# Who sends the zero fills in the first tiles of an attention, expert and feed-forward kernel

## The edit

The six fills of `x_sorted` go from SyncE to GpSimd, which sends them behind score products 1, 2, 3, 5, 6 and 8, between the weight quarters that follow products 4, 7, 9 and 11. SyncE drops the two `y_sorted` fills behind the loads of tiles 2 and 3 (counted from 0); every later fill moves up by two, so four rather than two of them stand behind the last tile's loads. The bytes moved are the same.

```diff
+            FIRST_FILLS = QT - 4
...
                     if b:
-                        fill_slot(E + QT - 2 + par)
+                        fill_slot(E + FIRST_FILLS + par)
                 for it in range(1, QT // 2):
                     for par in range(2):
                         load_tile(b, 2 * it + par, par, False, b * QT + 2 * it + par - 2)
                         if b == 0 and it == 1 and par == 0:
                             sp.wait_ge(s_const, 6)
-                            for e in range(EARLY_SLOTS):
-                                for i in range(EARLY_SLOTS - e):
-                                    sp.dma_start(x_sorted[e * REGION + i * P:e * REGION + (i + 1) * P, :],
-                                                 zeros[:]).then_inc(s_blank, 16)
-                        fill_slot(E + b * QT + 2 * it + par - 2)
-            for s in range(E + T - 2, MAX_SLOTS):
+                        if b:
+                            fill_slot(E + FIRST_FILLS + 2 * it + par)
+                        elif it > 1:
+                            fill_slot(E + par)
+            for s in range(E + FIRST_FILLS + QT, MAX_SLOTS):
                 fill_slot(s)
...
             pool.wait_ge(s_qk[0], 48)
             pool.wait_ge(s_v[0], 48)
-            for i in range(4):
-                pool.wait_ge(s_qkdone, (4, 7, 9, 11)[i])
-                load_quarter(0, i)
+            early_rows = [e * REGION + i * P for e in range(EARLY_SLOTS) for i in range(EARLY_SLOTS - e)]
+            pool.wait_ge(s_const, 6)
+            for j in range(1, 12):
+                pool.wait_ge(s_qkdone, j)
+                if j in (4, 7, 9, 11):
+                    load_quarter(0, (4, 7, 9, 11).index(j))
+                elif j < 10:
+                    row = early_rows[(1, 2, 3, 5, 6, 8).index(j)]
+                    pool.dma_start(x_sorted[row:row + P, :], zeros[:]).then_inc(s_blank, 16)
```

## The program it belongs to

```
scores = q @ k.T / sqrt(D)                    # B=2, H=8, S=768, D=64
keep   = pos_k < n_global (8)  or  0 <= pos_q - pos_k < n_local (96)
a      = softmax(where(keep, scores + alibi_bias, -1e9));  attn = a @ v
x      = attn as (1536, 512)
e_idx  = argmax(x @ w_gate)                   # 8 experts, one for each token
x      = gate_prob * sigmoid(x @ w_output_gate)[e_idx] * (relu(x @ w1[e_idx]) @ w2[e_idx])
out    = ((x @ w_a) * (x @ w_b)) @ w_out      # d_ff 1536
```

## The kernel as it stood

| | before |
|---|---|
| median of 3 runs | 643.91 us (642.22 to 644.73) |
| the profiled execution | 642.73 us, span 641.0 us |
| TensorE matmul busy | 611.2 us, 95% of the span |
| VectorE, ScalarE, GpSimd busy | 274.0, 264.3, 99.6 us |
| granted TensorE clock, first four slices of 16 us, in tenths | 9, 9, 7, 9 |
| loads of k on the chain of waits | 2% of the span |
| score products (L696): idle time before them | 9.4 us, of it 7.7 behind a load of k |

### Profiler output for the unedited kernel

One profiled execution on the slowest core, in us unless ns is written; L12 is line 12 of the kernel. 1 busy time (PEld: TensorE's weight loads), 2 busy tenths in 40 slices (PEclk: granted clock), 3 DMA queues, 4 the chain that ended last, 5 costly groups with the idle time before them and its releaser, 6 DMA issues.

```text
span 641.0 us, 10530 instructions
## 1 busy us (share of the span) xinstructions
PE 611.2 (95%) x3282; PEld 496.2 (77%) x3283; DVE 274.0 (43%) x657; ACT 264.3 (41%) x503; POOL 99.6 (16%) x197
## 2 busy tenths in 40 slices
PE   8859999988999999998999999999999999999995
PEld 6646776767888888887888888888888888888884
DVE  7748888884555545547327311131211112111110
ACT  4738888554565465556436211132111122111112
POOL 5124343620100100104005000005000002000002
PEclk9979999999999999998999999999999999999999
DMA  6988888648666666567903000004000001000001
GB/s 204 259 251 269 233 273 246 207 172 311 216 230 210 198 231 226 180 230 248 353 22 119 30 0 1 1 0 132 0 0 0 0 0 65 0 0 0 0 0 65
DMA packets 37818, 83.06 MB, mean 130 GB/s; under 512 B 3104, under 2 KB 14496, under 8 KB 37408
## 3 DMA queue, kind: packets, MB, share of 16 engines
q0 software_dynamic: 13072, 53.51, 24.3%
q1 hardware_dynamic: 24720, 29.23, 15.5%
HBM read 65.37 MB, written 17.36 MB: 129 GB/s over the span
## 4 chain that ended last, share of the span: by engine, by line
PE 77%; DVE 8%; ACT 5%; DMA 4%; issue 3%; POOL 1%; ACTq 0%; DVEq 0%; POOLq 0%; SPq 0%
PE wide L635 14%; PE wide L637 14%; PE wide L636 14%; PE bank L635 9%; PE bank L637 9%; PE bank L636 9%; DVE score L1142 3%; ACT prob L887 2%; DMA k_sb<-k_in 2%; PE wide L737 2%; DMA raw<-wab_in 1%; DVE wbuf L1227 1%; PE wide L674 1%; PE bank L696 1%; DMA slot_x<-x_sorted 1%
## 5 line engine op out<-in xcount | busy, mean ns | idle before, releaser
L637 PE MATMUL wide<-ffn_xT,wbuf 128*128 128x512 f32 x288 | 112.0, 389 | 0.0
L635 PE MATMUL wide<-ffn_xT,wbuf 128*128 128x512 f32 x288 | 112.0, 389 | 0.0
L636 PE MATMUL wide<-ffn_xT,wbuf 128*128 128x512 f32 x288 | 112.0, 389 | 0.0
L1336 DVE TENSOR_TENSOR prod<-wide,a_sb 128x512 f32<-128x512 f32 x36 | 24.9, 691 | 195.4 <-ACT a_sb L1001 195.4
L1001 ACT ACTIVATE a_sb<-wide 128x512 f32<-128x512 f32 x36 | 21.5, 597 | 187.4 <-PE wide L637 187.4
L1227 DVE TENSOR_TENSOR wbuf<-raw,wbuf 128x2048 f32 (+1 forms) x36 | 80.9, 2287 | 36.4 <-ACT wbuf L910 35.5
L910 ACT ACTIVATE wbuf<-raw 128x2048 f32 (+1 forms) x36 | 67.0, 1907 | 18.9 <-issue 6.5
L636 PEld LDWEIGHTS wide<-ffn_xT,wbuf 128*128 128x128 f32 x288 | 54.1, 188 | 11.3
L635 PEld LDWEIGHTS wide<-ffn_xT,wbuf 128*128 128x128 f32 x288 | 54.1, 188 | 11.2
L637 PEld LDWEIGHTS wide<-ffn_xT,wbuf 128*128 128x128 f32 x288 | 54.1, 188 | 11.1
L887 ACT ACTIVATE prob<-score,negmax 128x256 f32<-128x256 f32 x96 | 47.8, 501 | 28.4 <-DVE negmax L1142 28.4
(11 more groups left out here) (187 smaller groups left out, 1025.6 us busy)
## 6 DMA issues: line engine op xcount, KB each, us to landing
raw<-w_in POOLq DMA_DIRECT2D x12, 2048.0 KB, 10.0
raw<-w_in POOLq DMA_DIRECT2D x16, 512.0 KB, 5.4
raw<-wab_in POOLq DMA_DIRECT2D x3, 2048.0 KB, 9.7
k_sb<-k_in SPq DMA_DIRECT2D x12, 448.0 KB, 5.9
slot_x<-x_sorted SPq DMA_DIRECT2D x17, 257.0 KB, 2.7
y_sorted<-slot_y SPq DMA_DIRECT2D x16, 257.0 KB, 6.2
y_sorted<-zeros SPq DMA_DIRECT2D x12, 257.0 KB, 5.4
q_sb<-q_in SPq DMA_DIRECT2D x12, 256.0 KB, 4.6
```

Source lines behind the costliest of these rows:

```text
L635: nc.tensor.matmul(out, left[0], right[0], start=first, stop=False)
L636: nc.tensor.matmul(out, left[0], right[1], start=False, stop=False)
L637: return nc.tensor.matmul(out, left[1], right[0], start=False, stop=last)
L1336: V.tensor_tensor(prod[:, f % 2, :], ab_ps[f % 2][1], a_sb[:], ALU.mult).then_inc(s_g, 1)
```

## Measured

New time over old: 0.9883, so faster.

The changed kernel takes 634.04 us in the median (632.71 to 637.94, 4 runs); the kernel before took 643.97 us beside it. The ratio is 0.9883, with a 95% interval of 0.9852 to 0.9914: faster by 0.9 to 1.5%. The quotient of these two medians, of four executions each, is 0.9846 and lies outside that interval; against the 642.68 us of the 28 executions of the kernel before that stood beside the first experiments it is 0.9866. The profiled execution took 634.83 us, span 633.0 us. The changed kernel's executions differ by the granted TensorE clock: 632.71 and 633.25 us at a mean of 0.999, 634.83 us at 0.994, 637.94 us at 0.991.

The account below looks back on a forecast made before the run. It took TensorE, busy 95% of the span, as the bound, so its standstills count. 643.9 less 7.7 for the wait, less 1.0 for the clock, plus 0.5 for competing fills, rounded to 636 us, range 633.0 to 640.0.

Parts of the forecast that it names:

- The main cause: First tiles: TensorE waits for tile 3's k, issued behind six zero fills; moving them removes the whole 7.67 us.
- The clock behind the wait: Tile 3 took 10.4 us against tile 2's 8.4 because the clock fell; up to 2 us more go, 1 taken.
- The price of the early fills: GpSimd's fills compete with early loads of tiles 1 and 2, two more y fills follow the last tile; 0.5 us charged.
- the idle DMA time between 12 and 20 us: DMA engines have gaps from 12 to 20 us, some 4 us; the fills (6 x 257 KB) mostly fall into them.
- the rival of a wait that is handed on to another tile: Early tiles: shared DMA engines split the wait over several tiles; time stays near 643 us; within 0.5% given 0.06.
- The sum: Whole kernel: 643.9 - 7.7 - 1.0 + 0.5, rounded to 636 us.
- The reason given: Tile 3's k would issue near 20.5 us without fills ahead and land before 30.62 us; fills mostly enter early gaps.
- the place of the load behind the fills in SyncE's queue: Tile 3's k was issued at 26.83 us behind six fills begun at 20.28; without them, issue near 20.5 us.

Follow-up runs that it names:

- the first experiments: Four runs, ratios to the kernel before: only y fills reordered 0.9994, only x fills moved 0.9896, six at once from GpSimd late 0.9985, from SyncE early 0.9962.

## Afterwards

### Why the prediction was right

The forecast was 636.0 us, from 633.0 to 640.0, faster; 634.04 us were measured against 643.97, a ratio of 0.9883 (0.9852 to 0.9914).

- **The main cause, as forecast.** Six zero fills of 257 KB, sent in one go from 20.28 us on, made the k of tile 3 land at 38.29 us, and TensorE stood still for 7.67 us. In the changed kernel that load goes out at 20.71 us, lands near 29.0 us, and the wait is gone. With these six `x_sorted` fills moved alone, the kernel took 636.87 us (ratio 0.9896); with the new order of the `y_sorted` fills alone 641.85 us (0.9994, no difference).
- **The clock behind the wait, forecast as 1 us, measured as 1.57.** The forecast had tile 3 slow because the clock fell in the wait, and counted on a part of that coming back. Tile 3 took 10.38 us at a granted clock of 0.83 behind the wait and takes 8.81 us at 1.00 without it.
- **The price of the early fills, forecast as 0.5 us, measured as 2.7.** This is the mis-sized term. The forecast had the fills slip into the idle DMA time between 12 and 20 us. They did fill it (from 10 to 22 us the busy share of the DMA engines rose from 0.66 to 1.01), but tile 2's k then took 10.2 us instead of 6.2, so that TensorE waits 1.23 us for it, and the clock fell to 0.83 for tile 2, which cost 1.50 us more. So the rival of a wait that is handed on to another tile was at work, at a sixth of the old wait. These numbers are the profiled execution's, 634.83 us; in the two of 632.71 and 633.25 us, with a mean clock of 0.999, the 1.50 us can hardly have been lost in full.
- **The sum.** 7.67 + 1.57 - 1.23 - 1.50 = 6.51 us up to tile 4, against 8.2 forecast (7.7 + 1.0 - 0.5). The profiled spans differ by 8.0 us, because 1.46 us more come from a stretch near 300 us in which the clock fell in the one execution and not in the other; with the six fills moved alone it fell there too, so it is not put down to the change. So the total of the two profiled executions came near the forecast by luck, with the help of a term that was not in it.
- **The reason given was half of it.** The forecast argued from two things: the place of the load behind the fills in SyncE's queue, and the idle DMA time before 20 us into which the fills would move. The first alone brings nothing that is clear of noise. With all six fills sent by GpSimd at about the old time (from 19.56 us on), nothing stood before tile 3's k in its queue, it was issued at 19.98 us, and it still took 13.89 us: a wait of 4.08 us, 640.18 us in all (ratio 0.9985, 0.9954 to 1.0016). Sent early they gained, but not in every form. With all six sent early by SyncE in one go, the wait moved to tile 2 (6.83 us, 640.72 us in all, ratio 0.9962). With all six sent early by GpSimd in one go there was a wait of 3.72 us at tile 3, and still the ratio of the change (636.11 us, 0.9883, 0.985 to 0.9917). With the change's own schedule sent by SyncE, as three, two and one fills between its loads, the waits were 0.88 and 0.31 us and the kernel took 632.25 us (ratio 0.9832, 0.9816 to 0.9849). So the gain comes from sending the fills earlier, from 8 to 20 us, and not as one burst in SyncE's queue. Spread, it came from either engine, and GpSimd brought nothing over SyncE.
- **What stays open.** Spreading the fills over a later stretch wasn't run. Why tile 2's k took 10.2 us in the changed kernel, and 6.2 with GpSimd's burst ahead of it, isn't settled: in the first a weight quarter went out 0.1 us before it, in the second 1.6 us behind it, and no run moved that quarter alone. Nor is it settled why one burst in SyncE's queue cost so much more than one in GpSimd's, which also began 2.6 us later. The 1.8 us between 632.25 and 634.04 us agree with the clock of tile 2, which fell in the profiled execution of the changed kernel (1.50 us) and not in that of the schedule sent by SyncE, and two executions of the changed kernel at a mean clock of 0.999 took 632.71 and 633.25 us; no run held the clock fixed.

### What to carry to other kernels

In this case a load that landed late was delayed by what stood before it in its own queue (tile 2's k took 15.79 us behind six fills in SyncE's queue, and 6.2 us with the six in GpSimd's) and by what moved beside it on the same DMA engines (13.89 us for tile 3's k with the six fills sent beside it from GpSimd, 8.3 us in the changed kernel); a move to another queue takes away only the first. So bulk work without a deadline goes out early, into time in which the DMA engines have gaps, and rather in pieces between the loads that have a deadline than in one burst: in each of the three runs with a burst a load still came late (waits of 4.08, 6.83 and 3.72 us), though the early burst on GpSimd's queue cost no time over the spread fills (0.9883 both). And a wait of TensorE is to be priced twice, by its length and by the clock of the tile behind it, which may fall (here 7.67 us and 1.57 us, then 1.23 us and 1.50 us) or not (waits of 0.88 and 0.31 us).

### What the hardware showed that was not expected

A short wait can cost as much clock as a long one: behind 1.23 us of waiting and behind 7.67 us the granted clock of the next tile was 0.83 both times, and the tile took 1.5 to 1.6 us longer. In the kernel before the clock sat at the lower of its two levels, 1.2 of 2.4 GHz, from 36 to 40 us (0.50, first row), which is the end of the wait and the first products of tile 3. With SyncE sending the spread fills, behind waits of 0.88 and 0.31 us, it didn't fall (second row, 22 to 31 us).

```profile
36.00:40.00 4.00, 1.71 (x10) 1.07 (x12) 0.25 (x1) 0.00 (x0) 1.31 (x2) 0.50 1.10 334
```

```profile
22.00:31.00 9.00, 8.35 (x80) 6.34 (x80) 6.59 (x35) 6.40 (x21) 2.77 (x10) 1.00 1.02 317
```

The length of a wait doesn't decide it, though. In the kernel before a wait of 1.81 us at 139 us left the clock at 1.00, and one of 1.83 us at 301 us took it to 0.79 for the next 8 us. Nor did the longest wait cost most: behind 4.08 us of waiting, with GpSimd's burst at the old time, tile 3 took 11.62 us at 0.73, 2.8 us more than the 8.81 us it takes at 1.00.

With SyncE sending all six zero fills early, from 8.02 us on, its queue was slow and let nothing of GpSimd's through. The DMA view of 13 to 20.5 us in that run (packets; then the queues, with packets, MB, share of 16 engines):

```profile
DMA packets 898, 1.45 MB, mean 193 GB/s; under 512 B 93, under 2 KB 225, under 8 KB 898
...
q1 hardware_dynamic: 898, 1.45, 110.8%
```

The same stretch with GpSimd sending all six from 10.58 us on:

```profile
DMA packets 1486, 2.18 MB, mean 291 GB/s; under 512 B 110, under 2 KB 1006, under 8 KB 1485
...
q0 software_dynamic: 429, 1.44, 69.8%
q1 hardware_dynamic: 1056, 0.72, 39.1%
```

In the first all 898 packets are SyncE's (q1), although GpSimd had issued a weight quarter at 13.14 us; it landed 12.1 us later. In the second both queues move, at half as much again. The Trainium skill (DMA: Bandwidth & Descriptors, "Issuing engines are not separate DMA queues") says that DMAs of several engines run on the same 16 engines and interleave, and that issuing from more of them saves only issue time. The spread fills agree with the last part (0.9832 from SyncE, 0.9883 from GpSimd); the early bursts don't (0.9962 and 0.9883), and in SyncE's no interleaving is to be seen for 7.5 us. There the measurement decides. It isn't so in every burst of SyncE's: in the kernel before, where it sent the six from 20.28 us on, 205 of the 1324 packets from 21 to 30 us are GpSimd's, at 307 GB/s in all. What held GpSimd's queue back, the runs don't show.
